# Attention softmax: row sums in three parts, the normalising split evenly between GpSimd and VectorE, and the second pair's scores issued before the first transposes

**Profile.** The page is one execution under the profiler, slowest core; times in us unless marked ns, Lnnn a source line. Parts: engine busy times, 40 slices in busy tenths (PEclk is TensorE's granted clock), DMA queues, the critical chain, the costliest instruction groups (busy, mean ns, idle before and its releaser), DMA issues.

```text
span 1524.4 us, 17332 instructions
## 1 busy us (share of the span) xinstructions
PE 1477.3 (97%) x6804; PEld 1199.9 (79%) x6804; DVE 592.1 (39%) x1099; ACT 331.9 (22%) x683; POOL 86.1 (6%) x114
## 2 busy tenths in 40 slices
PE   4878999999999999999999999999999999999999
PEld 3555888888888888888888888888888888888887
DVE  5666545333332333333233332323333333343433
ACT  4656302021120211202021120202111122122211
POOL 3664000000000000000000000000000000000000
PEclk9888999999999999999999999999999999999999
DMA  4120201010110101011010101101011010011002
GB/s 160 63 74 12 78 34 56 0 55 1 55 44 11 55 0 55 0 55 55 0 55 0 55 0 55 55 0 55 0 42 42 1 42 28 15 42 42 0 0 83
DMA packets 41261, 56.27 MB, mean 37 GB/s; under 512 B 2176, under 2 KB 20736, under 8 KB 41216
## 3 DMA queue, kind: packets, MB, share of 16 engines
q1 hardware_dynamic: 36320, 53.26, 10.1%
q10 hardware_dynamic: 4896, 2.41, 0.5%
HBM read 52.51 MB, written 3.15 MB: 37 GB/s over the span
## 4 chain that ended last, share of the span: by engine, by line
PE 92%; POOL 5%; DVE 1%; issue 1%; ACT 0%; POOLq 0%
PE ps L488 30%; PE ps L490 30%; PE ps L489 30%; POOL pr L360 5%; PE ps L433 1%; PE ps L407 1%; DVE pr L927 1%; PE ps L511 0%; PE ps L564 0%; DVE pt L962 0%; PE ps L453 0%; POOL rk L350 0%; POOL pt L337 0%; DVE wh L916 0%; DVE wl L916 0%
## 5 line engine op out<-in xcount | busy, mean ns | idle before, releaser
L488 PE MATMUL ps<-xh,wh 128*128 128x512 f32 x1056 | 411.5, 390 | 0.0
L490 PE MATMUL ps<-xl,wh 128*128 128x512 f32 x1056 | 411.3, 390 | 0.0
L489 PE MATMUL ps<-xh,wl 128*128 128x512 f32 x1056 | 410.8, 389 | 0.0
L488 PE MATMUL ps<-wh,hh 128*128 128x512 f32 x912 | 360.3, 395 | 0.0
L490 PE MATMUL ps<-wl,hh 128*128 128x512 f32 x912 | 359.8, 394 | 0.0
L489 PE MATMUL ps<-wh,hl 128*128 128x512 f32 x912 | 359.8, 394 | 0.0
L709 ACT ACTIVATE hh<-ps 128x512 fp32r<-128x512 f32 x192 | 114.9, 598 | 856.8 <-PE ps L490 855.9
L1143 DVE SCALAR_TENSOR_TENSOR hl<-ps,hh 128x512 fp32r<-128x512 f32 x192 | 132.4, 691 | 347.6 <-ACT hh L709 347.6
L1160 DVE SCALAR_TENSOR_TENSOR acc<-ps,g_now,acc 128x512 f32<-128x512 f32 x168 | 126.1, 751 | 296.4 <-PE ps L490 296.4
L488 PEld LDWEIGHTS ps<-xh,wh 128*128 128x128 f32 x1056 | 198.2, 188 | 41.9 <-issue 0.6
L490 PEld LDWEIGHTS ps<-xl,wh 128*128 128x128 f32 x1056 | 198.2, 188 | 41.6
(11 more groups left out here) (92 smaller groups left out, 551.1 us busy)
## 6 DMA issues: line engine op xcount, KB each, us to landing
raw<-in_w_dram SPq DMA_DIRECT2D x32, 1024.0 KB, 6.9
rk<-in_k_dram SPq DMA_DIRECT2D x8, 384.0 KB, 4.4
rq<-in_q_dram SPq DMA_DIRECT2D x8, 384.0 KB, 4.9
raw<-in_w_a_dram SPq DMA_DIRECT2D x6, 512.0 KB, 3.6
raw<-in_w_b_dram SPq DMA_DIRECT2D x6, 512.0 KB, 4.6
raw<-in_w_out_dram SPq DMA_DIRECT2D x6, 512.0 KB, 5.6
out_dram<-acc SPq DMA_DIRECT2D x12, 256.0 KB, 2.0
vs<-in_v_dram ACTq DMA_DIRECT2D x6, 384.0 KB, 3.2
```

The lines of the kernel that those rows point to most:

```text
L488: nc.tensor.matmul(o, ah, bh, start=first, stop=False)
L489: nc.tensor.matmul(o, al, bh, start=False, stop=False)
L490: return nc.tensor.matmul(o, ah, bl, start=False, stop=last)
```

**Starting point.**

| | us |
|---|---|
| median of 3 runs | 1524.65 (1524.46 to 1524.96) |
| profiled execution | 1526.24 |
| its span, first to last instruction | 1524.4 |
| outside the span | 1.8 |
| TensorE busy in the span | 1477.3 (97%) |
| VectorE busy | 592.1 (39%) |
| ScalarE busy | 331.9 (22%) |
| GpSimd busy | 86.1 (6%) |
| mean granted TensorE clock | 0.986 of 2.4 GHz |

**Computes.**

```python
scores = scale * np.matmul(q, k.transpose(0, 1, 3, 2))      # B=2, H=8, S=768, D=64
scores = np.where(is_sink | in_window, scores, -1000000000.0)  # 4 sinks, window 128
a = np.exp(scores - np.max(scores, axis=-1, keepdims=True))
a = a / (np.sum(a, axis=-1, keepdims=True) + 1e-09)
attn_out = np.matmul(a, v)
...
for e in range(E): out += P[:, e:e + 1] * (np.maximum(x @ w1[e], 0.0) @ w2[e])
...
return (a * b @ w_out).astype(np.float32)
```

**Modification.**

`row_sums` and `reciprocals` run in three parts of two tiles. The first and second parts stand between masks: sums of tiles 0 and 1 after the mask of tile 2, their reciprocals after the mask of tile 3, and so on; the third parts stand where the second parts stood. GpSimd normalises tiles 0 to 2 (0 and 1 for the last pair) and VectorE tiles 3 to 5 (2 to 5). The sink columns stand after GpSimd's second tile. In iteration -1 each pair of score tiles of pair 1, with its masks and exponentials, stands ahead of the turn of pair 0 and its copies, which stood ahead of them.

```diff
         def pool_tiles(p):
-            return QT - 3 if p >= PAIRS - 1 else QT - 1
+            return QT - 4 if p >= PAIRS - 1 else QT - 3
...
             def normalise(p, tiles):
                 for j in tiles:
-                    pool.wait_ge(s["recip"], 2 * p + 1 + j // 3)
+                    pool.wait_ge(s["recip"], 3 * p + 1 + j // 2)
...
-                    normalise(p, own[:3])
+                    normalise(p, own[:2])
                     if p + 2 < PAIRS:
                         sink_columns(p + 2)
-                    normalise(p, own[3:])
+                    normalise(p, own[2:])
...
                 def pair(p):
                     for q in range(4):
+                        if p == -1 and q < 3:
+                            scores(p + 2, (2 * q, 2 * q + 1))
                         if p + 1 >= 0:
                             turn(p + 1, q)
-                        if p + 2 < PAIRS and q < 3:
+                        if p >= 0 and p + 2 < PAIRS and q < 3:
                             scores(p + 2, (2 * q, 2 * q + 1))
 
-                for p in range(-2, PAIRS - 1):
+                scores(0, range(QT))
+                for p in range(-1, PAIRS - 1):
...
@@ ScalarE, pair(p) @@
-                    if 0 <= p + 1 < PAIRS:
+                    if p >= 0 and p + 1 < PAIRS:
                         copy_turned(p + 1, q)
                     if p + 2 < PAIRS and q < 3:
                         exps(p + 2, (2 * q, 2 * q + 1))
+                    if p == -1:
+                        copy_turned(p + 1, q)
...
             def sums_of(p, part):
                 b = p % B
-                return esum[:, 2 * b:2 * b + 2, 3 * part:3 * part + 3]
+                return esum[:, 2 * b:2 * b + 2, 2 * part:2 * part + 2]
 
             def row_sums(p, part):
-                dve.wait_ge(s["exped"], 2 * QT * p + 6 * (part + 1))
+                dve.wait_ge(s["exped"], 2 * QT * p + 4 * (part + 1))
...
             def reciprocals(p, part):
-                dve.wait_ge(s["sums"], 2 * p + part + 1)
+                dve.wait_ge(s["sums"], 3 * p + part + 1)
...
             def normalise(p):
 
-                dve.wait_ge(s["recip"], 2 * p + 2)
+                dve.wait_ge(s["recip"], 3 * p + 3)
...
@@ VectorE, pair(p) @@
-                    if 0 <= p + 1 < PAIRS:
+                    if p >= 0 and p + 1 < PAIRS:
                         copy_turned(p + 1, q)
                     if p + 2 < PAIRS and q < 3:
                         if p >= -1 or q > 0:
-                            mask_scores(p + 2, (2 * q, 2 * q + 1))
-                        if q == 1:
-                            row_sums(p + 2, 0)
-                        if q == 2:
-                            reciprocals(p + 2, 0)
+                            mask_scores(p + 2, (2 * q,))
+                        if q > 0:
+                            row_sums(p + 2, q - 1)
+                        if p >= -1 or q > 0:
+                            mask_scores(p + 2, (2 * q + 1,))
+                        if q > 0:
+                            reciprocals(p + 2, q - 1)
+                    if p == -1:
+                        copy_turned(p + 1, q)
                 if p + 2 < PAIRS:
-                    row_sums(p + 2, 1)
+                    row_sums(p + 2, 2)
                 if 2 <= p + 3 < PAIRS:
                     split_pair_lo(p + 3)
                 if p + 2 < PAIRS:
-                    reciprocals(p + 2, 1)
+                    reciprocals(p + 2, 2)
                     normalise(p + 2)
```

**Effect.** The edit saved 1.5% of the run time.

The changed kernel takes 1502.37 us (median of 4 runs, 1502.23 to 1502.72) against 1524.81 for the kernel before in the same comparison: a ratio of 0.9853, 95% interval 0.9836 to 0.987, 22.4 us less. The forecast was 1509.7, in a range of 1501 to 1520; the gain is one and a half times the 15 us of the sum.

A forecast was written before the change was run, and what follows sets the result against it. No engine is full; the order of hand-overs bounds the attention, with GpSimd working over half a period while others wait. Gains 10.3 (periods) + 2.0 (last period) + 2.4 (start) + 0.2 (tail), say 15 us, give 1509.7 us, range 1501 to 1520.

The forecast's parts named there:

- Stretch A: VectorE from normalising to first mask: six multiplications in 1.8 us, wait of 1.26 gone; 3.57 us becomes 3.4 (up to 4.4).
- Stretch B: VectorE from first mask to second copy: turn no longer waits for GpSimd's tiles; 3.49 us becomes 1.3, the largest gain.
- Stretch C: VectorE from second to third copy, set by TensorE's scores and transposes: stays 3.6 us at low clock, 2.85 at full.
- Stretches D and E: VectorE from third copy to last row sums, 3.31 to 3.55 us; then on to normalising, unchanged at 3.14 us.
- The periods: Five attention periods between VectorE's normalising starts: 17.07 us each becomes 15.0, a gain of 2.07 each, 10.3 us together.
- full clock: Rival: TensorE's idle stretch gets too short for the clock to fall; period 13.7 us, gain 24 us, 1500.5 us; 12%.
- The last period: The shorter period up to the last pair's normalising, without splitting: 14.37 us becomes 12.4, a gain of 2.0 us.
- The start: Up to pair 1's normalising: scores no longer wait for the first turn; 42.18 becomes 39.8 us, gain 2.4 (2.0 to 3.5).
- The tail: Last pair's normalising to its first copy: eight multiplications instead of six, 4.0 to 5.3 us against 4.53; 0.2 us gained.
- GpSimd and the splitting: GpSimd's sixth multiplication can meet VectorE's splitting and take 2.58 us in place of 0.96; claimed to cost nothing.
- little of the gain stays: Rival: periods shorten little (16.2 us, total 1518) or stay 17.07, the sum of two clock stretches (1520); together 27%.
- GpSimd and VectorE exclude each other: Rival: each VectorE multiplication waits for one of GpSimd's (0.96 us); period 19.0, some 13 us slower, 1538 us; 4%.

The follow-up runs named there:

- the run with both waits filled: Kernel before plus extra identity transposes on TensorE in both its waits for GpSimd (18 and 10 per pair from pair 1 on): 1516.54 us, ratio 0.9946.
- the new start alone: Kernel before with only iteration -1 reordered (scores, masks, exponentials of pair 1 ahead of pair 0's turns and copies): 1517.8 us, ratio 0.9951.

**Why the prediction came out as it did.**

**By its own signs:** the starts of the normalising were to be 15.0 us apart, and under 14 was to show it wrong; they are 13.55 apart. The low stretch was to come in most periods; it came in one of five. The other signs came true: GpSimd is done first, the second copy does not wait, the six take 1.72 us. So the account of the order holds and that of the clock does not. The time, 1502.37 us, lies nearer to the rival's 1500.5 than to the forecast's 1509.7; that it is in the range is owed to the width of the range, which was laid to take in most of that rival, and not to the sum.

**What bounds the kernel before:** right in the order, and half blind in the clock. The low stretch had been seen and it had been said that it covers the work that follows GpSimd; its price, 1.95 us of a period, was not worked out, though rows at both levels stood beside each other.

**Stretch A** (3.4): measured 3.17 (80.84 to 84.01). Six multiplications took 1.72 us against 1.8; of the two bounds the row with GpSimd idle was the right one. The first turn no longer waits for GpSimd.

**Stretch B** (1.3): 1.14 (84.01 to 85.15), the masks alone, as was given for the full clock.

**Stretch C** (3.6): 2.73 (85.15 to 87.88). This is the term that was mis-sized, by 0.87 of the 1.45 us that the period came out shorter. It was taken at the low clock; at the full one I had put 2.85, and named ScalarE's copy after its exponentials as what takes over, which it does. In the one period with a low stretch (second copy 56.99, third 60.55) it is 3.56 us.

**Stretches D and E** (3.55 and 3.14): 3.39 and 3.12.

**The periods:** 5 x 2.07 = 10.3 us were forecast and 16.6 found. The step that failed is the one on the clock: that TensorE would be idle for 2 to 3 us ahead of VectorE's first copy, so that the clock falls once in most periods. The second turn's transposes of one head run in that time, since they need VectorE's normalising and not its copy, and what is left are two waits of 0.98 and 0.82 us; the clock fell once in all. The rival "full clock" had the period at 13.7 (it is 13.54) and the time at 1500.5, and had got a chance of 12%. I had taken the low clock for nearly a given of the stage. With the waits for GpSimd filled it stayed at 1.00 (the run with both waits filled), so it came with those waits, although not after every one of them.

**The last period** (2.0): 3.5 us, the same miss. **The start** (2.4): 3.0, with pair 1 at 39.15 where 39.8 stood. One thing in it had been put at nothing: the sink columns, now a tile earlier on GpSimd, wait 1.16 us there for the load of the next queries and keys, ahead of tile 2, which the first turn needs:

```profile
24.99 0.40 POOL L350 COPY rk<-rk 128x80 f32<-128x80 f32 x1 [1.16 <-DMA rq<-in_q_dram]
```

In the other kernels with the sink columns in that place this wait is 0.97 to 2.85 us, so a us or so between the starts of two of them can be this load alone.

**The tail** (0.2): 0.8 to the first copy, 3.71 us against 4.53; eight multiplications took 2.26 us (118.77), near the lower of the two figures.

**GpSimd and the splitting:** it was to meet the sixth multiplication and cost nothing. It met it for the last 0.3 us only (90.77 to 92.68, the splitting from 92.36) and was not held up: its last ones take 1.91 us for two.

**Of the rivals:** "little of the gain stays" leaned on the equality of the period with the two clock stretches. The runs show that the clock did lengthen the old period, from 15.1 to 17.07, but that equality holds nothing once TensorE no longer waits. "GpSimd and VectorE exclude each other" fell: where they ran side by side throughout, VectorE's multiplications took 0.44 to 0.46 us each on the mean (1.76 and 1.84 for four, 2.77 for six) against 0.29 alone, and no single one in any of these kernels took more than 0.60, where GpSimd's take 0.96. (Its sum in the working is 14.1 us and not 13, which changes nothing.) The Trainium skill, "SBUF — State Buffer", "Who interferes with whom", has the second of the two block fully; here no run shows that for these multiplications.

**What was right for a reason that is not the main one:** the forecast gave the gain to the split of the tiles. By the runs a period at the full clock goes from 15.1 to 14.4 by the split alone, to 12.85 by the three parts alone, and to 13.54 by both. The early start of GpSimd, which the working mentioned only to say that it would be done in time, is what shortens the path; the split then takes part of it back. The times agree in sign: 1499.46 and 1498.15 without the split, 1502.37 with it, although both intervals still overlap that of the change.

**What to carry to other kernels.**

When the bounding engine waits for an input that a coarser step holds back, look first at how early that input can be had in finer parts, before work is moved off the engine: here 2.25 us a period against 0.7. Read what the clock did on the instructions of the chain itself, and price a period at both levels: a low clock behind a wait can go when the wait goes, as it did here in four periods of five, so that a removed wait can be worth more than its length. Measure an edit that bundles several parts with each part alone, since one of them may cost what another brings.

**What the runs showed of the hardware.**

- The same 104 matmuls and transposes of a period kept TensorE busy for 13.5 us at a mean granted clock of 0.80 and 11.1 at 1.00, and a period of unchanged order took 17.07 and 15.12 us. Transposes of an identity matrix in TensorE's waits were enough to keep the clock at 1.00.
- A kernel can run at two lengths of period with the same instructions: with the new start alone the periods went 14.18, 15.10, 15.89, 16.95, 17.00 us, as the low stretches set in behind the second. Here an edit at the start alone, which brought pair 1 forward by 1.8 us, moved the total by 8 us.
- Six multiplications of 128x272 on VectorE took 1.72 us with GpSimd idle, 2.15 to 2.29 with GpSimd's own beside a part of them and 2.77 beside all; four took 1.18 with GpSimd idle and 1.76 to 1.84 beside them.
- The same waits of TensorE, 0.98 and 0.82 us, were followed by a fall of the granted clock in one period and by none in another, and a low stretch of 3.4 us cost a period between 0.17 and 1.06 us, by what lay under it.
